# Weights loaded behind the first queries and keys, low parts split anew between VectorE and GpSimd, and shorter masks in a fused attention and two-mixture kernel

## The diff under test

The order of loads: ahead of everything SyncE now issues the first two units' queries and keys, the first values and only one weight piece; the second weight piece comes behind the third unit's queries and keys, the sinks behind the second values, and each later piece is issued two steps ahead in the list instead of three. The first expert's w1 pieces are split from step 8 of the opening instead of step 2. The low parts: GpSimd no longer splits the first expert's weights, VectorE does (`w_lo` alone now counts them); GpSimd takes the low part of the queries from VectorE and makes it right after that of the keys. ScalarE makes the high parts of a unit's queries and keys in one copy into one tensor (`qk_h`) instead of two copies. In the masks, selections that select everything are left out: with a window of 128 that is one of the two for each block. GpSimd's routing constants move to the step of the embeddings.

```diff
@@ -263,8 +263,8 @@
 
     for k in range(ticks_until(needs(0) if near else G)):
         go_on_attending()
-        if near and k % 3 == 2 and k // 3 < W1P:
-            plan.append(("split_w", 0, k // 3))
+        if near and k % 3 == 2 and 2 <= k // 3 < 2 + W1P:
+            plan.append(("split_w", 0, k // 3 - 2))
     for k in range(0 if near else W1P):
         plan.append(("split_w", 0, k))
     u = 0
@@ -388,8 +388,8 @@
         xTl = [sb(f"xTl{k}", [P, KT, CMAX], F32R, first if near else ctx) for k in range(XB)]
         raw_qk = sb("raw_qk", [P, RAWS, 2, 2, P], F32, where)
         raw_v = sb("raw_v", [P, D], F32, where)
-        q_hl = sb("q_hl", [P, H, P], F32R, where)
-        k_h = sb("k_h", [P, H, KW], F32R, where)
+        qk_h = sb("qk_h", [P, H, P + KW], F32R, where)
+        q_hl, k_h = qk_h[:, :, 0:P], qk_h[:, :, P:P + KW]
         k_l = sb("k_l", [P, H, KW], F32R, where)
         v_h = sb("v_h", [P, VV, D], F32R, where)
         v_l = sb("v_l", [P, VV, D], F32R, where)
@@ -574,24 +571,26 @@
                 load_qk(eng, once, n)
             load_v(eng, once, 0)
             if near:
-                load_sinks(eng, once, 0)
-                for n in range(RING_A):
-                    load_w(eng, once, n)
+                load_w(eng, once, 0)
             for step in plan:
                 kind = step[0]
                 if kind == "split_qk" and raw_no[step[1:]] + RAWS < len(raws):
                     load_qk(eng, once, raw_no[step[1:]] + RAWS)
+                    if near and raw_no[step[1:]] == 0:
+                        load_w(eng, once, 1)
                 elif kind == "split_v" and step[1] + 1 < G:
                     load_v(eng, once, step[1] + 1)
+                    if near and step[1] == 0:
+                        load_sinks(eng, once, 0)
                 elif kind == "split_sinks" and step[1] + 1 < B:
                     load_sinks(eng, once, step[1] + 1)
                 elif kind == "split_w":
                     _, l, k = step
                     if not near and l == 0 and k == 0:
                         once.wait_ge(x_lo, x_parts(G - 1))
-                        for n in range(RING_A):
+                        for n in range(RING_A - 1):
                             load_w(eng, once, n)
-                    load_w(eng, once, l * WP + k + RING_A)
+                    load_w(eng, once, l * WP + k + RING_A - 1)
             once.wait_ge(steered, 1)
             sp_slots(eng, once, 0)
 
@@ -650,10 +649,12 @@
                 linked(eng.memset(masks[:, at:at + cols_of[i]], 0.0))
                 for col, j in blocks_of[i]:
                     m, off = masks[:, at + col:at + col + P], (i - j) * P
-                    linked(eng.affine_select(out=m, in_=m, compare_op=ALU.is_ge, fill=MASKED, base=off,
-                                             pattern=[[-1, P]], channel_multiplier=1))
-                    linked(eng.affine_select(out=m, in_=m, compare_op=ALU.is_ge, fill=MASKED, base=window - 1 - off,
-                                             pattern=[[1, P]], channel_multiplier=-1))
+                    if off < P - 1:
+                        linked(eng.affine_select(out=m, in_=m, compare_op=ALU.is_ge, fill=MASKED, base=off,
+                                                 pattern=[[-1, P]], channel_multiplier=1))
+                    if window - 1 - off < P - 1:
+                        linked(eng.affine_select(out=m, in_=m, compare_op=ALU.is_ge, fill=MASKED, base=window - 1 - off,
+                                                 pattern=[[1, P]], channel_multiplier=-1))
                     some = min(max(n_sink - j * P, 0), P)
                     if some:
                         linked(eng.memset(masks[:, at + col:at + col + some], 0.0))
@@ -693,13 +694,23 @@
                 kind = step[0]
                 if kind == "mask":
                     mask(step[1])
-                elif kind == "split_qk" and step[4]:
-                    _, g, p, _, _ = step
+                elif kind == "split_qk":
+                    _, g, p, use_q, use_k = step
                     n = raw_no[step[1:]]
                     heads = slice(2 * p, 2 * p + 2)
-                    once.wait_ge(k_hi, k_nth(n))
-                    eng.tensor_tensor(k_l[:, heads, k_place(g)], raw_qk[:, n % RAWS, 1, :, :],
-                                      k_h[:, heads, k_place(g)].bitcast(F32), ALU.subtract).then_inc(k_lo, 1)
+                    once.wait_ge(qk_hi, n + 1)
+                    if use_k:
+                        eng.tensor_tensor(k_l[:, heads, k_place(g)], raw_qk[:, n % RAWS, 1, :, :],
+                                          k_h[:, heads, k_place(g)].bitcast(F32), ALU.subtract).then_inc(k_lo, 1)
+                        once.wait_ge(k_lo, k_nth(n))
+                    else:
+                        once.wait_ge(v_lo, (g // NB + 1) * NB)
+                        once.wait_ge(scaled, g * PAIRS + p)
+                    if use_q:
+                        low = q_hl[DH:P, heads, :]
+                        eng.tensor_tensor(low, raw_qk[DH:P, n % RAWS, 0, :, :], low.bitcast(F32),
+                                          ALU.subtract).then_inc(q_lo, 1)
+                        once.wait_ge(q_lo, q_nth(n))
                 elif kind == "split_v":
                     g = step[1]
                     once.wait_ge(v_hi, g + 1)
@@ -731,14 +742,8 @@
                         at = p % 2 * 2 * SINKS
                         eng.tensor_copy(sink_e[:, :, at:at + 2 * SINKS].rearrange("p c (h s) -> p c h s", h=2),
                                         kept).then_inc(sink_kept, 1)
-                elif kind == "split_w" and step[1] == 0:
-                    _, l, k = step
-                    hi, lo = split_of(k)
-                    once.wait_ge(piece_in[k % RING_A], 16 * (k // RING_A + 1))
-                    once.wait_ge(w_hi, k + 1)
-                    eng.tensor_tensor(lo, ring_a_piece(l, k), hi.bitcast(F32), ALU.subtract).then_inc(w_lo0, 1)
-                    if k == WP - 1:
-                        constants()
+                elif kind == "embeddings":
+                    constants()
 
             once.wait_ge(begun_made, 1)
             once.wait_ge(route_consts, 7)
@@ -814,14 +819,18 @@
                     n = raw_no[step[1:]]
                     heads = slice(2 * p, 2 * p + 2)
                     once.wait_ge(qk_in[n % RAWS], 16 * (n // RAWS + 1))
-                    if use_q:
-                        if g:
-                            once.wait_ge(scored, 2 * ((g - 1) * PAIRS + p + 1))
-                        eng.copy(q_hl[:, heads, :], raw_qk[:, n % RAWS, 0, :, :]).then_inc(q_hi, 1)
-                    if use_k:
-                        if not near and g >= NB:
+                    if use_q and g:
+                        once.wait_ge(scored, 2 * ((g - 1) * PAIRS + p + 1))
+                    if use_q and use_k:
+                        j = 1 + g % NB % KV
+                        parts = qk_h[:, heads, 0:P + KV * P].rearrange("p h (c t) -> p c h t", t=P)[:, 0:j + 1:j, :, :]
+                        eng.copy(parts, raw_qk[:, n % RAWS, :, :, :]).then_inc(qk_hi, 1)
+                    elif use_q:
+                        eng.copy(q_hl[:, heads, :], raw_qk[:, n % RAWS, 0, :, :]).then_inc(qk_hi, 1)
+                    else:
+                        if g >= NB:
                             once.wait_ge(scored, 2 * (g // NB) * NB * PAIRS)
-                        eng.copy(k_h[:, heads, k_place(g)], raw_qk[:, n % RAWS, 1, :, :]).then_inc(k_hi, 1)
+                        eng.copy(k_h[:, heads, k_place(g)], raw_qk[:, n % RAWS, 1, :, :]).then_inc(qk_hi, 1)
                 elif kind == "split_v":
                     g = step[1]
                     once.wait_ge(v_in, 16 * (g + 1))
@@ -1024,12 +1033,6 @@
                                       ALU.mult).then_inc(gates_made, 1)
                     once.wait_ge(tau_in_s, 16)
                     eng.reciprocal(rtau[:, :], tau_in[:, :]).then_inc(rtau_made, 1)
-                elif kind == "split_qk" and step[3]:
-                    _, g, p, _, _ = step
-                    n = raw_no[step[1:]]
-                    low = q_hl[DH:P, 2 * p:2 * p + 2, :]
-                    once.wait_ge(q_hi, q_nth(n))
-                    eng.tensor_tensor(low, raw_qk[DH:P, n % RAWS, 0, :, :], low.bitcast(F32), ALU.subtract).then_inc(q_lo, 1)
                 elif kind == "min":
                     _, g, p = step
                     n, i = g * PAIRS + p, g % NB
@@ -1079,7 +1082,7 @@
                         once.wait_ge(x_hi, 2 * (2 * g + half) + h + 1)
                         eng.tensor_tensor(x_place(xTl, g, half, h), head_out(h), x_place(xTh, g, half, h).bitcast(F32),
                                           ALU.subtract).then_inc(x_lo, 1)
-                elif kind == "split_w" and step[1] > 0:
+                elif kind == "split_w":
                     _, l, k = step
                     n, u = l * WP + k, loads[l]
```

(5 more changed lines are left out.)

## What the kernel has to compute

```python
# q, k, v: (2, 8, 768, 64); n_sink 4, window 128
scores = np.matmul(q, k.transpose(0, 1, 3, 2)) / sqrt(64)
keep = (pos[None, :] < n_sink) | ((rel >= 0) & (rel < window))   # rel = query - key
scores = np.where(keep, scores, -1e9); scores -= scores.max(-1)
a = np.exp(scores); a /= a.sum(-1) + 1e-9
x = np.matmul(a, v)                        # -> (1536, 512)
p = domain_probs / (domain_probs.sum(-1) + 1e-9)
x = sum(p[:, e:e+1] * (np.maximum(x @ w1[e], 0) @ w2[e]) for e in range(4))     # w1 512x1024
# second mixture: cosine of x with 8 expert embeddings / tau, softmax, argmax
out[i] = gate[i] * (np.maximum(x[i] @ w1b[e_i], 0) @ w2b[e_i])                  # 8 experts
```

## Baseline

| what | value |
|---|---|
| time, median of 3 runs | 915.16 us (913.79 to 915.81) |
| the profiled execution | 914.99 us, span 913.2 us |
| busy share of the span | PE 92%, PEld 82%, DVE 53%, ACT 46%, POOL 21% |
| 0 to 15 us | PE 2.70 us busy, POOL 6.33, DMA share 0.61 |
| 65 to 70 us | PE 1.73 us busy, granted clock 1.00 |
| 70 to 80 us | PE 10.00 us busy, granted clock 0.83 |
| 560 to 685 us | PE 124.16 us busy |
| low part of a w1 piece on VectorE, L1089, later experts | mean 1.230 us (x48) |
| low part of a query pair on VectorE, L1032, 0 to 68 us | mean 0.496 us (x16) |

### Its profile

The page is one execution under the profiler, slowest core; times in us unless marked ns, Lnnn a source line. Parts: engine busy times, 40 slices in busy tenths (PEclk is TensorE's granted clock), DMA queues, the critical chain, the costliest instruction groups (busy, mean ns, idle before and its releaser), DMA issues. The chain is left out here.

```text
span 913.2 us, 12579 instructions
## 1 busy us (share of the span) xinstructions
PE 839.9 (92%) x4464; PEld 744.4 (82%) x4464; DVE 483.0 (53%) x917; ACT 416.7 (46%) x833; POOL 192.8 (21%) x227
## 2 busy tenths in 40 slices
PE   2479999999999999999999999999992899999995
PEld 1469798998989989898998989989981787787884
DVE  2584675744257575246756413446326556756452
ACT  4584573734356464244545413225223446556351
POOL 5965421311122131112212000000003021121210
PEclk9999999999999999999999999999995899999999
DMA  5433433522134362213424211244204719648250
GB/s 179 152 96 108 155 104 126 181 94 96 34 128 139 105 195 92 71 35 127 150 85 159 70 53 40 105 139 139 70 24 151 276 68 360 220 155 303 73 187 25
DMA packets 48475, 115.72 MB, mean 127 GB/s; under 512 B 4919, under 2 KB 4935, under 8 KB 48400
## 3 DMA queue, kind: packets, MB, share of 16 engines
q1 hardware_dynamic: 44096, 104.25, 33.7%
q0 software_dynamic: 2576, 7.39, 2.4%
q10 hardware_dynamic: 1728, 3.15, 0.9%
HBM read 108.47 MB, written 7.08 MB: 127 GB/s over the span
## 5 line engine op out<-in xcount | busy, mean ns | idle before, releaser
L1292 PE MATMUL bank<-xTh,w1h 128*128 128x384 f32 x512 | 174.0, 340 | 2.4 <-DVE xTl L1080 2.4
L1294 PE MATMUL bank<-xTh,w1l 128*128 128x384 f32 x512 | 171.9, 336 | 0.0
L1293 PE MATMUL bank<-xTl,w1h 128*128 128x384 f32 x512 | 171.9, 336 | 0.0
L1292 PE MATMUL bank<-w2h,hTh 128*128 128x512 f32 x384 | 155.0, 404 | 0.0
L1293 PE MATMUL bank<-w2l,hTh 128*128 128x512 f32 x384 | 151.7, 395 | 0.0
L1294 PE MATMUL bank<-w2h,hTl 128*128 128x512 f32 x384 | 151.5, 395 | 0.0
L887 ACT ACTIVATE hTh<-bank 128x384 fp32r<-128x384 f32 x128 | 62.9, 492 | 191.6 <-PE bank L1294 191.6
L1094 DVE SCALAR_TENSOR_TENSOR hTl<-bank,hTh 128x384 fp32r<-128x384 f32 x128 | 71.0, 555 | 109.2 <-ACT hTh L887 108.6
L1292 PEld LDWEIGHTS bank<-xTh,w1h 128*128 128x128 f32 x512 | 96.5, 188 | 3.2 <-DVE xTl L1080 2.6
L1293 PEld LDWEIGHTS bank<-xTl,w1h 128*128 128x128 f32 x512 | 96.6, 189 | 0.6
L1294 PEld LDWEIGHTS bank<-xTh,w1l 128*128 128x128 f32 x512 | 96.5, 188 | 0.0
(11 more groups left out here) (184 smaller groups left out, 1481.4 us busy)
## 6 DMA issues: line engine op xcount, KB each, us to landing
ring_a<-w1a SPq DMA_DIRECT2D x52, 512.0 KB, 3.5
ring_a<-w2a SPq DMA_DIRECT2D x52, 512.0 KB, 3.7
ring_b<-w1b SPq DMA_DIRECT2D x32, 512.0 KB, 5.4
ring_b<-w2b SPq DMA_DIRECT2D x32, 512.0 KB, 8.4
raw_qk<-qk SPq DMA_DIRECT2D x48, 256.0 KB, 3.2
raw_v<-v SPq DMA_DIRECT2D x12, 256.0 KB, 3.3
x<-acc ACTq DMA_DIRECT2D x12, 256.0 KB, 2.0
raw_vs<-vsinks SPq DMA_DIRECT2D x2, 192.0 KB, 3.9
```

Source lines behind the costliest of these rows:

```text
L1292: eng.matmul(o, ah, bh, start=start, stop=False)
L1293: eng.matmul(o, ah, bl, start=False, stop=False)
L1294: return eng.matmul(o, al, bh, start=False, stop=stop)
```

## On the chip

Run time went down by 0.61%.

The changed kernel is faster by about 0.6%: 911.58 us median of nine runs (908.58 to 912.00) against 916.90 us for nine runs of the kernel before that were made beside them; the ratio is 0.9939, with a 95% interval of 0.9924 to 0.9954. The forecast was 906 us, between 901.5 and 910.5 us, that is about 9 us less than the 915.16 us of the first three runs; measured are 5.3 us less.

What follows compares the result with a forecast made beforehand. Nothing before the first expert is bound by TensorE, so bringing that expert forward moves the end about equally. 9.4 + 2.9 + 3.5 - 5.6 - 1.5 = 8.7 us earlier gave 906 us, between 901.5 and 910.5 us.

Steps and rivals of the forecast that it cites:

- four weight splits of 2.34 us, 9.4 us together, leave it for VectorE: Opening, GpSimd's chain that TensorE's turning waits for: moving the first expert's weight splits to VectorE saves 9.4 us.
- the 1.5 us of the stretch from 45 us on: From 45 us: query splits on GpSimd and weight splits on VectorE may cost another 1.5 us.
- The queries' term: GpSimd-bound stretch of the opening: about eight query low parts at 0.7 us each on GpSimd cost 5.6 us.
- The masks' term: Opening, GpSimd: six mask selections after the first mask go, at 0.49 us each, saving about 2.9 us.
- The loads' term: Opening, third pair's queries and keys: one weight piece ahead instead of three, estimated 3.5 us less.
- The way to the other side: Twelve opening pairs: GpSimd's query splits set the pace, scores wait 1 us longer, first expert's weights late: 918 us; slower 0.04.

## Review

### Why the prediction was half right

The place was right: the opening sets the end, and a first expert that starts 4.45 us earlier ends the kernel by about as much earlier (3.9 us by the spans, 5.3 us by the medians). The direction was right too. The size was not: the sum foresaw about 9 us, and its largest term failed.

**What brings the gain: masks and load order, not the swap.** Seen one at a time, putting the mask selections back makes the first expert start 3.33 us later (68.77 us instead of 65.44), and putting the order of loads and the place of the first weight splits back 1.74 us later (67.18). Putting the division of low parts back, on the other hand, makes it start 2.61 us earlier (62.83), and the kernel takes 0.9899 of the time before, where the changed kernel takes 0.9939. So the main cause of the measured 0.6% is that GpSimd makes seven mask selections fewer and that the third pair's queries and keys arrive sooner (10.74 us instead of 12.85); together with the merged high copy these are worth 7.1 us at the first expert (69.89 to 62.83), and the new division takes 2.6 us back. For the masks the times show it as well (0.9969 with the selections back); for the order of loads they do not (0.9945, within the interval of the changed kernel), and there the start of the first expert in one trace is all the evidence. Undoing the four parts one by one gives 3.33 + 1.74 + 3.49 - 4.69 = 3.87 us of the 4.45, where the forecast had 2.9 + 3.5 + 9.4 - 5.6 - 1.5 = 8.7 us for the masks, the loads, the weights' move and the queries' move; the other 0.6 us are not assigned to any part, the merged copy of high parts, which was not tried alone, among them.

**The step that failed: "four weight splits of 2.34 us, 9.4 us together, leave it for VectorE".** They do leave GpSimd, but with these splits alone put back on GpSimd the first expert starts at 68.93 us, only 3.49 us later, so the term was worth 3.5 us and not 9.4. The busy time of a group was taken for its share of the path. Two things took the place of the splits, 5.9 us together. VectorE works in order: in front of each of its four weight splits it stood 1.1 us for ScalarE's high copy, and then split for 1.2 to 1.65 us, with the next pair's minimum and sums queued behind; GpSimd stood idle 2.70 us for these sums at the fifth rescaling, and 0.71 us for ScalarE ahead of it. With the weight splits moved behind the minimum these waits fell from 3.4 to 1.35 us, and the first expert started 1.62 us earlier (63.82 us). And VectorE's split slows GpSimd: a rescaling beside it took 1.49 us instead of 0.61, and three such operations cost 2.5 us more; with the splits moved, four still cost 3.0 us. The Trainium skill, in "SBUF — State Buffer", section "Who interferes with whom", says that a VectorE instruction with two inputs in SBUF contends with GpSimd instructions that read SBUF. The trace agrees: the weight split that began at 23.34 us ended at 24.57, and the rescaling recorded from 23.55 us ended at 25.04, 0.47 us later, a little under its usual 0.61 us.

**What VectorE's share would cost was looked for too late.** The forecast charged the weight splits on VectorE only within the 1.5 us of the stretch from 45 us on; before that it put them at nothing. But all four were over by 34.3 us. Up to 45 us VectorE had free time (before the change it was busy 10.64 us of the last 15), and this did not help: a split put ahead of the next pair's minimum delayed that minimum, and GpSimd with it.

**The queries' term was roughly right.** 0.7 us was estimated for one low part of 64x256 on GpSimd, and 0.726 us was measured, 0.80 us from one start to the next. The forecast gave it 5.6 us in the stretch where GpSimd sets the pace, and up to 1.5 us more from 45 us on together with the weight splits on VectorE. With the queries alone back on VectorE the first expert starts 4.69 us earlier (60.75 us), and the kernel takes 907.98 us, 0.9865 of the time before. So this part of the change is the one that holds the kernel back, and in the stretch that was named for it: 4.26 us of the lead are there at the fifth rescaling (27.92 us instead of 32.18). From 45 us on it costs little, although GpSimd has no gap at all between the ninth and the twelfth rescaling of the changed kernel.

**The masks' term was right** (2.9 us foreseen for six selections, 3.3 us measured for all seven). **The loads' term was too large** (3.5 us foreseen at the third pair): the third pair arrives 2.1 us sooner than before, 10.74 us instead of 12.85. Where the queries are split on VectorE it arrives at 9.91 us; with the change SyncE first waits about 0.8 us for GpSimd's query split of the first pair, whose buffer the third pair takes. The old order of loads, put back alone, brought the third pair at 14.36 us, 3.6 us later, of which 1.74 us reached the first expert, part of the rest because that run also had the weight splits two pairs earlier, as before.

**The way to the other side did not come.** The forecast's way to a slower kernel was that GpSimd, with a query split in every pair, would become the pace of the opening pairs at 1 us more for each, and that the first expert's weights would come late. GpSimd did run without a gap in the later opening pairs, but at 3.4 us a pair (44.25 to 57.67 us over four) against 3.2 before; and the first expert's weights were ready in good time, split by 34.3 us for a start at 65.4.

### What to carry to other kernels

When several engines hand a small chain on to each other, moving work off the busiest one gains only until the next link: price the move by what the receiving engine will wait for in order, and by what it slows on the other engine while it runs, not by the busy time that it removes. Split a combined change into its parts before it is kept; here two parts paid 5 us and a third took half of that back. The start of the stage that saturates the limiting engine is a finer yardstick than the whole time, whose runs spread by 3 us for one kernel; but it comes from one trace, and it should be read several times before differences of a microsecond are built on, which was not done here.

### What the hardware showed beyond that

A GpSimd subtraction over 64 partitions took as long as one over 128: 0.72 us each for 256 elements a partition. Halving its rows saved nothing.

TensorE's granted clock dips for some microseconds, at different times in the two kernels. Before, after 2 us with hardly any work (0.11 us busy), it was 0.61 and 0.54 in the first four microseconds of the first expert, close to the lower level of 1.2 GHz (windows of the kernel before, the clock is the third figure from the right):

```profile
68.00:70.00 2.00, 0.11 (x1) 0.11 (x2) 1.90 (x6) 1.04 (x3) 1.63 (x4) 1.00 0.69 206
70.00:72.00 2.00, 2.00 (x9) 2.00 (x10) 1.48 (x6) 0.00 (x0) 0.55 (x1) 0.61 0.15 56
72.00:74.00 2.00, 2.00 (x9) 2.00 (x9) 0.00 (x0) 0.00 (x0) 0.00 (x0) 0.54 0.41 129
74.00:76.00 2.00, 2.00 (x13) 2.00 (x12) 0.56 (x1) 1.43 (x2) 0.12 (x1) 1.00 0.04 10
```

After, the first expert runs at the full clock from its start (1.00 from 60 to 100 us); a dip lies ahead of it, in 45 to 60 us (0.89), and another at 105 to 115 us, beside a gap (3.41 of 5 us busy):

```profile
105.00:110.00 5.00, 3.41 (x17) 3.33 (x17) 1.61 (x5) 0.00 (x0) 0.00 (x0) 0.80 0.00 0
110.00:115.00 5.00, 5.00 (x28) 4.97 (x27) 3.00 (x9) 4.51 (x9) 0.21 (x1) 0.86 0.09 11
```

From the first expert's start to 680 us, the stretch where TensorE is the limit, both kernels lose about as much full clock, 1.7 us before (2 x 0.39 + 2 x 0.46) and 1.4 after (3.41 x 0.20 + 5 x 0.14), so the dips do not explain the difference. With the old division of low parts put back more is lost: TensorE was granted 0.50 from 62 to 68 us, most of it after the first expert's start at 62.83 us, and half of the 5.17 us in which it was busy there, about 2.6 us, is gone.
